# Identity products on TensorE ahead of the first turns, block 5's scores on a shorter wait, and the first values loaded after pair 1's rows

**Trace summary.** How to read it: one execution, slowest core, us unless ns; L and a number is a source line. 1 busy time by engine, 2 the same in 40 slices (tenths; PEclk the granted TensorE clock), 3 DMA queues, 4 the chain that set the end, 5 groups by cost and what they waited for, 6 DMA issues and landing times.

```text
span 786.9 us, 14905 instructions
## 1 busy us (share of the span) xinstructions
PE 770.8 (98%) x4600; PEld 607.9 (77%) x4601; DVE 500.4 (64%) x1238; ACT 295.9 (38%) x738; POOL 248.0 (32%) x305
## 2 busy tenths in 40 slices
PE   6999999999999999999999999999999999999996
PEld 3666666556888888888888888889998888888885
DVE  5878788886452466656666576654658465665653
ACT  4677677775011120113101211012226165554652
POOL 4776767777850000002000200002221323333332
PEclk9999999999999999999999999999999999999999
DMA  9253345511357320001000010000172466666464
GB/s 197 63 119 92 95 110 119 117 48 42 104 67 2 84 91 0 1 1 54 0 0 0 0 54 1 0 1 1 54 206 76 136 227 213 210 200 214 160 221 141
DMA packets 88154, 69.27 MB, mean 88 GB/s; under 512 B 66962, under 2 KB 66962, under 8 KB 88104
## 3 DMA queue, kind: packets, MB, share of 16 engines
q1 hardware_dynamic: 83192, 62.93, 30.7%
q0 software_dynamic: 3696, 5.38, 2.1%
q10 hardware_dynamic: 1216, 0.30, 0.2%
HBM read 62.97 MB, written 8.84 MB: 91 GB/s over the span
## 4 chain that ended last, share of the span: by engine, by line
PE 73%; DMA 14%; issue 5%; DVE 3%; POOL 2%; POOLq 1%; SPq 0%; DVEq 0%
PE psum L1381 49%; DMA xg<-out_dram,rec_next 7%; PE psum L1351 6%; PE psum L1300 6%; PE psum L1329 6%; DMA out_dram<-y_rows,rec_now 4%; PE psum L1282 2%; DMA out_dram<-y_rows,rec_early 2%; PE psum L1428 1%; PE psum L1491 1%; DVE neg_max L913 1%; POOL rec_next L641 1%; DVE we L1226 1%; PE psum L1432 1%; POOL x_keep L655 1%
## 5 line engine op out<-in xcount | busy, mean ns | idle before, releaser
L811 ACT ACTIVATE g<-psum 128x512 f32<-128x512 f32 (+1 forms) x80 | 44.4, 555 | 306.9 <-PE psum L1381 304.4
L1113 DVE TENSOR_TENSOR g<-psum,g 128x512 f32<-128x512 f32 (+1 forms) x80 | 51.0, 638 | 156.1 <-ACT g L811 154.0
L596 POOL DMA_INDIRECT lists<-rec,slot_i x18 | 19.2, 1069 | 329.9 <-DVE slot_i L1051 326.0
L571 POOL TENSOR_SCALAR probs<-probs,row_inv 128x384 f32<-128x384 f32 (+2 forms) x96 | 98.9, 1039 | 52.9 <-DVE row_inv L920 52.9
L1381 PE MATMUL psum<-x_hi,wi_hi 128*128 128x512 f32 x256 | 100.1, 391 | 0.0
L1381 PE MATMUL psum<-x_hi,wi_lo 128*128 128x512 f32 x256 | 99.7, 389 | 0.0
L1381 PE MATMUL psum<-x_lo,wi_hi 128*128 128x512 f32 (+1 forms) x256 | 99.6, 389 | 0.0
L714 ACT ACTIVATE probs<-psum,neg_max 128x576 f32<-128x576 f32 (+2 forms) x144 | 74.5, 526 | 32.9 <-DVE neg_max L913 31.5
L1143 DVE TENSOR_TENSOR we<-w_half,we x96 | 59.4, 690 | 35.0 <-ACT we L696 35.0
L913 DVE TENSOR_REDUCE neg_max<-psum 128x1 f32<-128x576 f32 (+2 forms) x144 | 63.0, 484 | 15.0 <-PE psum L1329 14.9
L696 ACT ACTIVATE we<-w_half (+1 forms) x112 | 60.1, 620 | 32.6 <-PE psum L1582 28.3
(11 more groups left out here) (237 smaller groups left out, 1492.7 us busy)
## 6 DMA issues: line engine op xcount, KB each, us to landing
w_half<-in_moe_w_dram SPq DMA_DIRECT2D x64, 512.0 KB
out_dram<-x_rows SPq DMA_DIRECT2D x18, 256.0 KB
q_rows<-in_q_dram SPq DMA_DIRECT2D x30, 144.0 KB, 3.0
k_rows<-in_k_dram SPq DMA_DIRECT2D x30, 144.0 KB, 3.2
v_rows<-in_v_dram SPq DMA_DIRECT2D x32, 128.0 KB, 2.3
w_raw<-in_moe_w_in_dram SPq DMA_DIRECT2D x16, 256.0 KB, 3.6
w_raw<-in_moe_w_out_dram SPq DMA_DIRECT2D x16, 256.0 KB, 2.5
wide_x<-w_rows SPq DMA_DIRECT2D x4, 256.0 KB, 5.0
```

The source lines that it names most:

```text
L571: pool.tensor_scalar(p, p, row_inv[:, j, m:m + 1], None, ALU.mult).then_inc(short_normed, 1)
L1113: dve.tensor_tensor(g_f, h_at(f, first, last), g_f, ALU.subtract).then_inc(g_done, 1)
```

**Timings so far.**

| what | value |
|---|---|
| median of 3 runs | 788.35 us (788.07 to 789.05) |
| the profiled execution's own time | 788.5 us |
| its span in the trace | 786.9 us |
| TensorE matmul busy | 770.8 us (98%) |
| TensorE busy in 0 to 5 us, and in 5 to 7.5 us | 0.00 us, 2.15 us |
| TensorE busy in 21 to 26 us, and in 40 to 120 us | 5.00 us, 80.00 us |
| sync engine issues the loads of pair 0's values | 2.94 to 5.19 us |
| granted TensorE clock, mean | 0.998 |
| GpSimd's write of the identity ends | 1.69 us |
| DMA share of 16 engines in 7.5 to 9.3 us | 1.10 |

**Task.**

```python
scores = scale * np.matmul(q, k.transpose(0, 1, 3, 2))      # q, k, v: (4, 8, 576, 64)
mask = block_i >= block_j                                   # blocks of 64 positions
scores = np.where(mask, scores, -1000000000.0)
scores = scores - np.max(scores, axis=-1, keepdims=True)
attn = np.exp(scores)
attn = attn / (np.sum(attn, axis=-1, keepdims=True) + 1e-09)
return np.matmul(attn, v)
...
x = _moe_ref(x=x, **moe_kwargs)       # g = h - tanh(h), h = x @ w_in; g @ w_out
return _moe2_ref(x=x, **moe2_kwargs)  # one of 8 experts for each token
```

**Modification.** Three edits. TensorE does eight products of the identity with itself (128 by 128, float32) as soon as the identity is written; their result lies in the PSUM columns of block 8's scores, which are written again by the real scores. In step 0, block 5's product waits for the first turns' copies alone (`k` and `q`, turn 0), and the wait for the second turns' copies stands between it and block 8's product. The sync engine issues the loads of pair 1's rows before those of pair 0's values.

```diff
@@ sync engine @@
             for n in range(2):
                 for h in range(2):
                     load_first(sp, q, q_rows, n, h)
+            load_pair(1)
             load_values(sp, 0)
-            load_pair(1)
             load_raw(0)
             load_raw(1)
@@ tensor engine @@
         def _(pe):
+
             pe.wait_ge(ident_ready, 1)
+            for n in range(8):
+                pe.matmul(scores(8)[:, 0:P], ident[:], ident[:], start=True, stop=True, skip_group_check=True)
             pe.wait_ge(bank_zero, 5)
             pe.wait_ge(swap_ready, 2)
@@ score(u, j) @@
                 if j == 0:
-                    pe.wait_ge(act_free, A_TURN["k", u, 1])
-                    pe.wait_ge(dve_free, D_TURN["q", u, 1])
+
+                    pe.wait_ge(act_free, A_TURN["k", u, 0])
+                    pe.wait_ge(dve_free, D_TURN["q", u, 0])
...
                 if j == 0:
 
                     product(1, 5, 0, BLK * 6).then_inc(five_scored, 1)
+                    pe.wait_ge(act_free, A_TURN["k", u, 1])
+                    pe.wait_ge(dve_free, D_TURN["q", u, 1])
                     product(0, 8, 0, 512)
                     pe.wait_ge(five_scored, u + 1)
                     mm = product(0, 8, 512, SEQ)
```

**Forecast.** The prediction took TensorE to be never idle from about 21 us, with only the chain before it to shorten: 0.5 us from block 5's earlier scores plus 1.2 from the clock make 1.7 us, giving 786.65 us, range 785.8 to 788.3.

**Outcome.** The kernel needs nearly the same time, 0.21% less.

The changed kernel takes 786.88 us (median of 20 executions) against 788.26 us for the kernel before beside it: ratio 0.9979, 95% interval 0.9972 to 0.9986, so 1.7 us less (1.1 to 2.2 us). The two medians by themselves differ by 1.38 us; the ratio leaves out one slow execution of 797.90 us, and its interval holds both figures. The execution profiled here took 786.07 us, the shortest of the 20; its span is 784.4 us. In the trace every later stage starts 1.9 to 2.0 us earlier, and that difference is complete by 21 us.

A forecast was written before the change was run, and what follows sets the result against it.

The forecast's parts named there:

- The rows show a TensorE at its lower level until about 12.5 us: At the kernel's start, durations do not fit full speed: the array works at roughly its lower level until about 12.5 us.
- The clock gives back 1.0 to 1.2 us: First turns and two steps' scores: identity products raise the clock before the scores, likely giving 1.0 to 1.2 us in all.
- Block 5's shorter wait gives 0.5 us: First scores: block 5's need only the first turns' copies, so start about 0.5 us earlier, in the gap 7.20 to 7.72.
- Pair 1's rows arrive before TensorE asks: Early loads: pair 1's last rows, issued some 2.2 us earlier, cost nothing and keep the other gains from being lost.
- VectorE's, ScalarE's and GpSimd's work passes the shift on: Behind the scores: these engines' serial work is unchanged and passes on the whole shift; later pairs gain nothing.
- never idle from 21 us on: From about 21 us TensorE is never idle, so the change can shorten only what lies before that.
- The strongest way to end slower: At the start: identity products of 0.6 us end near 6.5 us, clock no sooner; about 789.4 us; chance of slower 0.07.

**Why the prediction was right, and where its terms were off.**

The forecast was 786.65 us, 1.7 us less than before, and 786.88 us was measured, 1.7 us less by the ratio (0.9979, interval 0.9972 to 0.9986). **The main cause of the gain is that TensorE's clock is at its upper level from about 5 us on instead of from about 12.** In the four traces with eight identity products the turns reached 246 ns before the first scores; in the four traces without them, or with four, every first turn took 364 ns or more. With the identity products left out, pair 0's turns took 364 ns again, and 1.12 us of the 1.93 us by which pair 0's first product with the values had moved up were lost; with four products in place of eight it was 1.39 us. The gain is whole only together with the new order of the loads: with the old order alone put back, the first product with the values came 1.38 us later, 0.70 us of it because TensorE waits 1.5 us for pair 1's rows, and 0.68 because the clock rose later in that execution, whether by chance or not.

The 1.93 us can be taken apart by the traces. Three moments mark the path: VectorE's first maximum over the scores, its first correction of the row sums (which needs the exponentials), and pair 0's first product with the values. With the identity products and the new order of the loads, but the two waits of the first step left as before, the first maximum comes at 8.45 us instead of 9.97: the scores start 0.57 us earlier, as the turns begin later by some 0.2 us (the identity products overrun the rows' landing) but run faster, and the time from there to the maximum is 1.30 us instead of 2.25. That is 1.52 us, and it is the clock's, for the new order of the loads by itself left the first maximum where it was (10.00 us). The shorter wait adds 0.09 us (8.45 to 8.36). A further 0.32 us come because VectorE's copy of pair 1's queries no longer stands ahead of the first row-sum correction. From there on everything is passed through: 9.61 us from the correction to the first product with the values in both, and the last product of the kernel starts at 777.9 us instead of 779.9.

Point by point:

- *The rows show a TensorE at its lower level until about 12.5 us, though the granted clock reads 1.00.* Right. The durations said it, the field did not: turns at 11.6 to 12.1 us took 364 ns, where they take 246 ns later, and the first score products took up to 1113 ns, as long as the same products in a stretch of another execution whose granted clock is recorded as 0.50. The Trainium skill, "TensorE: Matmul & The Clock Gate", section "Part 1: The HAM clock gate", says that the throttled state is the default and that activity releases it; the trace agrees, with turns of 368 ns in the kernel before and of 246 ns behind the identity products. The same page of the Trainium skill, section "Seeing it yourself", warns that single records of the clock are not to be fully trusted; the trace agrees, as 1.00 stands beside turns of 368 ns.
- *The clock gives back 1.0 to 1.2 us, 0.5 of them in the turns.* Right in mechanism, too small in size: 1.52 us, 0.57 of them ahead of the scores and 0.95 between their start and the first maximum.
- *Block 5's shorter wait gives 0.5 us.* This term was mis-sized, and it is the step that failed: the start of the scores was taken for their end. With only those two waits put back as they were before, the first product with the values came 0.10 us later. Block 5's and block 8's products run side by side, so the step still ends when block 8's do, and those wait for the second turns as before. The Trainium skill, "TensorEngine Tiling (Array Packing)", section "The Solution", calls 64 by 64 tiles independent; the trace agrees, with products of both blocks starting between 7.1 and 7.2 us. At the lower clock the short wait was worth no more: with four identity products, where the clock rose only at about 11 us, the way from the first turn to the first maximum took 4.92 us against 4.94 before. The change without identity products had its first maximum 0.53 us earlier than the order of the loads alone (9.47 against 10.00 us), but there the clock rose some 3 us sooner; why it did is open.
- *Pair 1's rows arrive before TensorE asks.* Nearly: TensorE waited 0.29 us for them, off the path, since the copy of pair 1's queries ended at 10.77 us and the correction at 11.04 us waited for the exponentials. The judgement that the new order keeps the gain and brings none by itself was right: alone it moved nothing (22.57 against 22.58 us).
- *VectorE's, ScalarE's and GpSimd's work passes the shift on.* Right, 9.61 us in both. Not foreseen was the 0.32 us of the queries' copy that had stood in VectorE's order. The forecast took TensorE to be never idle from 21 us on; between 21 and 200 us it idles 1.35 us, and 1.36 us with the change, so nothing hangs on that.
- *The strongest way to end slower, identity products of 0.6 us each that overrun the landing by 1.5 us.* It did not come about: the eight took 3.68 us together, 0.46 us each, and delayed the turns by 0.23 us.

That the sum came out is in part luck: the wait was counted 0.4 us too high, the clock 0.3 to 0.5 us too low, and 0.32 us stood in no term.

The trace shows 1.93 us at the first product with the values, the ratio of the times 1.7 (interval 1.1 to 2.2), so the two do not contradict each other. The spans of the two profiled executions differ by 2.5 us; 0.55 us of that is one late store that landed in 2.64 us instead of 3.19, which differs from execution to execution. Whether the typical gain is below 1.93 us is not settled. A candidate with some evidence is the fall of the clock described below: executions of the changed kernel with a mean granted clock of 0.999 or more took 786.07 to 786.42 us apart from one at 788.64, those with 0.998 or less 786.77 us or more, and the one fall seen in a trace cost 0.66 us. The evidence is weak, since the mean also takes in the kernel's last microseconds, where the granted clock read 0.84 in the trace of the kernel before (780 to 786 us).

**What to carry to other kernels.**

Look at the durations of like instructions early and late, not only at the granted clock: turns of 368 ns at the start beside 246 ns later stood for 1.5 us waiting to be taken. Throwaway products on an idle TensorE paid here when they reached without a break to the first real work; half as many, with a break of 1 us behind them, did not speed up the turns. What TensorE will ask for sooner must be loaded sooner in the same change. A wait moved off one of two products that run side by side buys only what the other leaves, here 0.1 us. And when the end of a kernel scatters by more than the gain (4.7 to 6.8 us from the last eight products' start to the last store), compare moments ahead of it in the traces, and take more than one trace.

**What the runs showed of the hardware that was not expected.**

- The clock's rise is not tied to a fixed moment of the same instruction stream. With eight identity products from 1.74 us on, it came between 4.9 and 5.3 us in two traces, at about 6.2 us in a third and at about 6.7 us in a fourth. The first maximum moved with it by up to 0.68 us. The two early rises are those with pair 1's rows loaded ahead of the values, the two late ones those with the old order; two against two do not tell chance from cause.
- Without identity products, or with four, the rise scattered more: behind 12.1 us in two traces, where TensorE had been idle 0.54 us between the turns and the scores; at about 9 us in one and about 11 us in another, both with a gap of about 0.1 us there. What set the moment in these four is open.
- The clock can fall again while the pipeline fills: in the run with the identity products alone the granted clock was 0.50 from 16.7 to 20.0 us, the lower of its two levels. From 13 to 16.7 us TensorE had been busy 2.19 us with several short gaps. The change with the loads in the old order had 2.20 us there, with nearly the same gaps, and kept 1.00.
- The granted clock in the profile's windows reads 1.00 from the start, also where the durations show the lower level (364 to 368 ns a turn instead of 246). It showed the fall during a run, not the level at which these runs began.
